# Attention and two feed-forward layers on one core: layer 2 in blocks of 512 tokens over four PSUM banks, with its weights loaded in place

## The chip, the cores and the metric

The kernel runs on one core of a Trainium2 chip. The metric is the device time of one execution in microseconds (us). The engines are TensorE (PE; its weight loads have a row of their own, PEld), VectorE (DVE), ScalarE (ACT), GpSimd (POOL) and SyncE (SP), which here issues all DMAs.

## The reference

```python
def _attn_ref(q, k, v, f):                      # (4, 8, 576, 64) each, f (4, 8, 576)
    scores = (1 / sqrt(64)) * q @ k.T           # per batch and head
    cum = cumsum(log(clip(f, 1e-4, 1.0)))
    scores = where(causal, -1e9, scores + cum[:, None] - cum[None, :])
    attn = exp(scores - max(scores));  attn /= sum(attn) + 1e-9
    return attn @ v

def _moe_ref(x, w_in, w_out, alpha):            # layer 1: x (2304, 512), w_in (512, 2048), w_out (2048, 512)
    h = x @ w_in
    return (maximum(h, 0) + alpha * minimum(h, 0)) @ w_out

def _moe2_ref(x, w_in, w_out):                  # layer 2, same shapes
    h = x @ w_in
    return where(h >= 1, h, where(h <= -1, 0, (h + 1) ** 2 / 4)) @ w_out
```

The output of the attention, 2304 tokens by 512, goes through layer 1 and then layer 2. All is float32.

## The kernel before

**Precision.** Each matmul operand is split into a high part (a copy rounded to the fp32r type) and a low part (the rest). A product of two operands is three matmuls: high by high, high by low, low by high. So weights exist as w_hi and w_lo, x as x_hi and x_lo, the activated hidden values g as g_hi and g_lo. The high part is made by ACT with a Copy, the low part by a subtraction, of weights on DVE for even chunks and on POOL for odd ones, of x and g on POOL.

**Blocks.** A feed-forward block T works on some tokens, which are the moving columns of its matmuls. Blocks 1 to 8 (NBLK = 8) are layer 1: odd ones 256 tokens, even ones 320. Blocks 9 to 16 are layer 2, each 288 tokens (BLK). The 2048 hidden values are 16 chunks of 128 (FC), in two halves of 8 (HALF). A half is 8 hidden steps and 7 out steps. A hidden step makes one hidden chunk: 4 slices of x times 3 matmuls, 12 matmuls at L588 into one bank of ps_u. The out steps sum the half's 8 chunks of g into 4 pieces of the output, 96 matmuls at L602. So a half has 96 + 96 matmuls, and a block 384. A "unit" is one hidden chunk or one output piece; units alternate over the two banks of ps_u, and PE waits (semaphore unit_read) until the unit two before was read.

**Elementwise work of a layer-2 hidden unit.** DVE reads the bank twice (L806 into r_tmp, L807 into g_tmp); ACT squares g_tmp (L690); DVE adds r_tmp to it (L812, at the next unit's turn); ACT copies it to g_hi (L685); POOL makes g_lo (L916). The first output piece of the half is started with the first six chunks; its chunks 6 and 7 are made up for 36 matmuls after the out steps began. g_tmp and r_tmp are rings of four. An output unit is copied (L820) or added (L822) into y_sum by DVE.

**Order.** Layer 1 runs interleaved with the attention in an order written out by `layer1_steps`, up to block 7. Block 8 and block 9 are written out without attention; blocks 10 to 16 are a hardware loop (Fori).

**Weights of layer 2.** w_hi and w_lo hold one layer's weights, 16 chunks of 128 x 1024. Layer 1's raw weights were loaded to w_raw, which has the addresses of w_lo. The chunks of layer 2 are loaded into an area of their own of 8 chunks, w_stage2 (512 KB each, L474): the first eight after the attention's last store, in SP's order right behind block 8's x, the others when a chunk of the area has been split. The split of chunk c waits until block 8 no longer needs the old chunk c: for the first 8 chunks that is after the first half of block 8, for the others after block 8. `REFILL` and `refill_steps` put one split (L700 on ACT; L836 on DVE or L927 on POOL) at every second step of block 8's second half and, for the second 8 chunks, of block 9's first half.

**x and y.** Layer 1's y goes to a scratch tensor in DRAM (L459) and comes back as x_raw (L453), which has the addresses of x_lo; block 9's x is loaded after y of block 7 was stored and its split, two parts of 3 and 1 slices (L677 on ACT, L906 on POOL), comes at the end of block 8. Block T's y is one store of 576 KB (L463).

Of the kernel before, what the change touches and what calls it, by code (L numbers as in the profile page):

```python
# [45 lines left out]
BLK = S // 2  # L46
WIDTH = max(SPLIT_X, S - SPLIT_X, BLK)
# [81 lines left out]
W1_SEMS = 8  # L129
W1_FIRST = 8  # L130
STAGE2 = 8
# [38 lines left out]
REFILL = [[step for step in block_steps() if step[1] == half][::2] for half in range(2)]  # L170


def refill_steps(T):


    steps, before = [], None
    for step in block_steps():
        chunk = None
        if T == NBLK and before in REFILL[1]:
            chunk = FC + REFILL[1].index(before)  # L180
        if T == NBLK + 1 and before in REFILL[0]:
            chunk = FC + HALF + REFILL[0].index(before)
        steps.append((step, chunk))
        before = step
    return steps + [(None, FC + HALF - 1)] if T == NBLK else steps
# [109 lines left out]
def attention_feed_forward(nc, qk, v, f, w1, w2, alpha, out):  # L295
# [7 lines left out]
    with ExitStack() as ctx:  # L303
# [10 lines left out]
        w_lo = sb("w_lo", [P, FC, 2 * DM], F32R)  # L314
        x_hi = sb("x_hi", [P, KC, WIDTH], F32R)
# [3 lines left out]
        y_sum = sb("y_sum", [P, KC, WIDTH])  # L319
        alpha_sb = sb("alpha_sb", [P, FC])  # L320
        ident = sb("ident", [P, P])
        causal = sb("causal", [P, WIDE + P])
        half_col = sb("half_col", [P, 1])
# [9 lines left out]
        g_tmp = sb("g_tmp", [P, RING, WIDTH])  # L333


        with ExitStack() as late:
            w_stage2 = sb("w_stage2", [P, STAGE2, 2 * DM], scope=late)
            r_tmp = sb("r_tmp", [P, RING, BLK], scope=late)

# [37 lines left out]

        s_w1 = [sem(f"w1_in{j}") for j in range(W1_SEMS)]
        s_wst2 = [sem(f"w2_staged{j}") for j in range(STAGE2)]
        s_whi, s_wlo, s_wlo_pool = sem("w_hi_ready"), sem("w_lo_ready"), sem("w_lo_by_pool_ready")  # L380
        s_x_in = [sem(f"x_in{part}") for part in range(len(X_PARTS))]
        s_xhi = [sem(f"x_hi_ready{part}") for part in range(len(X_PARTS))]
# [14 lines left out]
        def width(T):  # L397

            return (SPLIT_X if T % 2 == 1 else S - SPLIT_X) if isinstance(T, int) and T <= NBLK else BLK

# [7 lines left out]
        def _(sp):  # L408
# [39 lines left out]
            def load_x2(T):  # L448
                for part in range(len(X_PARTS)):
                    x_raw_free(T, part)  # L450
                    sp.wait_ge(s_stored, 16 * (T - NBLK + 1))
                    k0, k1 = X_PARTS[part]
                    sp.dma_start(x_raw[:, k0:k1, 0:BLK],  # L453
                                 y_dram[:, k0:k1, bass.ds(BLK * T - BLK * (NBLK + 1), BLK)]).then_inc(s_x_in[part], 16)

# [5 lines left out]
            def store_y2(T):  # L461
                sp.wait_ge(s_ufree, UNITS * T + UNITS)
                sp.dma_start(out[bass.ds(T - (NBLK + 1), 1), :, :, :].rearrange("a p k s -> (a p) k s"),  # L463
                             y_sum[:, :, 0:BLK]).then_inc(s_stored, 16)

            def load_w1(c):
                if c >= W1_SEMS:
                    sp.wait_ge(s_whi, c - W1_SEMS + 1)
                sp.dma_start(w_raw[:, c, :], w1[c, :, :]).then_inc(s_w1[c % W1_SEMS], 16)
# [48 lines left out]
            with sp.Fori(NBLK + 2, 2 * NBLK) as T:  # L518
                load_x2(T + 1)
                store_y2(T)  # L520
            store_y2(2 * NBLK)
            sp.wait_ge(s_stored, 16 * (2 * NBLK))
# [3 lines left out]
        def _(pe):  # L526
# [47 lines left out]
            def block_step(T, step, fresh=None):  # L574

                (kind, half, i), n = step, width(T)
                if kind == "hidden":
                    fc, u = half * HALF + i, unit_of(half, kind, i)
                    pe.wait_ge(s_ufree, UNITS * T + u - 1)
                    if fresh is not None:  # L580
                        w_low_wait(pe, fresh + fc)
                    for k in range(KC):
# [4 lines left out]
                        for w, x in ((w_hi, x_hi), (w_hi, x_lo), (w_lo, x_hi)):  # L587
                            last = nc.tensor.matmul(ps_u[:, u % 2, 0:n], w[:, fc, P * k:P * k + P], x[:, k, 0:n],  # L588
                                                    start=(k == 0 and x is x_hi and w is w_hi),
                                                    stop=(k == KC - 1 and w is w_lo))  # L590
                    last.then_inc(s_u, 1)
                    return
                for m, c0, c1 in PIECES[i]:
                    u = unit_of(half, "out", m)
                    if c0 == 0:
                        pe.wait_ge(s_ufree, UNITS * T + u - 1)
                    for c in range(c0, c1):
# [3 lines left out]
                        for w, x in ((w_hi, g_hi), (w_hi, g_lo), (w_lo, g_hi)):  # L601
                            last = nc.tensor.matmul(ps_u[:, u % 2, 0:n], w[:, fc, DM + P * m:DM + P * m + P], x[:, c, 0:n],  # L602
                                                    start=(c == 0 and w is w_hi and x is g_hi),
                                                    stop=(c == HALF - 1 and w is w_lo))
# [20 lines left out]
            with pe.Fori(NBLK + 2, 2 * NBLK + 1) as T:  # L625
                for step in block_steps():
                    block_step(T, step)


        @block.scalar  # L630
        def _(act):
# [37 lines left out]
            def x_high(T, part):  # L669
# [3 lines left out]
                else:  # L673
                    act.wait_ge(s_x_in[part], 16 * T - 16)
                act.wait_ge(s_u, UNITS * T - KC)
                w = width(T)
                nc.scalar.activation(x_hi[:, k0:k1, 0:w], x_raw[:, k0:k1, 0:w], ACT.Copy).then_inc(s_xhi[part], 1)  # L677
# [5 lines left out]
            def g_high(T, fc):  # L683
                w = width(T)
                nc.scalar.activation(g_hi[:, fc % HALF, 0:w], g_tmp[:, fc % RING, 0:w], ACT.Copy).then_inc(s_ghi, 1)  # L685

            def square(T, u, fc):
                act.wait_ge(s_ufree, UNITS * T + u + 1)
                t = g_tmp[:, fc % RING, 0:BLK]
                nc.scalar.activation(t, t, ACT.Square, bias=half_col[:, 0:1], scale=0.5).then_inc(s_sq, 1)  # L690

            def w_high(c):
                if c < FC:
                    act.wait_ge(s_w1[c % W1_SEMS], 16 * (c // W1_SEMS + 1))
                    src = w_raw[:, c, :]
                else:
                    act.wait_ge(s_wst2[c % STAGE2], 16 * ((c - FC) // STAGE2 + 1))
                    act.wait_ge(s_u, UNITS * NBLK + (HALF + KC if c < FC + HALF else UNITS))
                    src = w_stage2[:, c % STAGE2, :]
                nc.scalar.activation(w_hi[:, c % FC, :], src, ACT.Copy).then_inc(s_whi, 1)  # L700
# [31 lines left out]
            for step in block_steps():  # L732
                if step in REFILL[1]:
                    w_high(FC + REFILL[1].index(step))
                layer1_step(NBLK, step)
            x_split(NBLK + 1)
            for step in block_steps():
                if step in REFILL[0]:
                    w_high(FC + HALF + REFILL[0].index(step))
                layer2_step(NBLK + 1, step)  # L740
            with act.Fori(NBLK + 2, 2 * NBLK + 1) as T:
                x_split(T)
                for step in block_steps():
                    layer2_step(T, step)


        @block.vector
        def _(dve):
# [43 lines left out]
            def layer1_hidden(T, u, fc):  # L792
                w = width(T)
                t, hid = g_tmp[:, fc % RING, 0:w], ps_u[:, u % 2, 0:w]
# [6 lines left out]
            def layer2_hidden(T, u, fc):  # L801
                t, r, hid = g_tmp[:, fc % RING, 0:BLK], r_tmp[:, fc % RING, :], ps_u[:, u % 2, 0:BLK]
# [6 lines left out]
                for c in range(fc - (fc % HALF > 0), fc + (fc % HALF == HALF - 1)):  # L809
                    dve.wait_ge(s_sq, FC * (T - 1 - NBLK) + c + 1)  # L810
                    t = g_tmp[:, c % RING, 0:BLK]
                    nc.vector.tensor_tensor(t, t, r_tmp[:, c % RING, :], ALU.add).then_inc(s_g, 1)  # L812

            def out_unit(T, u, half, m):
                dve.wait_ge(s_u, UNITS * T + u + 1)
                y, part = y_sum[:, m, 0:width(T)], ps_u[:, u % 2, 0:width(T)]
# [16 lines left out]
            def w_low(c):  # L833
                dve.wait_ge(s_whi, c + 1)
                src = w_raw[:, c, :] if c < FC else w_stage2[:, c % STAGE2, :]
                nc.vector.tensor_tensor(w_lo[:, c % FC, :], src, w_hi[:, c % FC, :].bitcast(F32),  # L836
# [39 lines left out]
            with dve.Fori(NBLK + 2, 2 * NBLK + 1) as T:  # L876
                for step in block_steps():
                    block_step(T, step, 2)


        @block.gpsimd
        def _(pool):
# [19 lines left out]
            def x_low(T, part):  # L902
                k0, k1 = X_PARTS[part]
                pool.wait_ge(s_xhi[part], T)
                w = width(T)
                nc.gpsimd.tensor_tensor(x_lo[:, k0:k1, 0:w], x_raw[:, k0:k1, 0:w], x_hi[:, k0:k1, 0:w].bitcast(F32),  # L906
# [6 lines left out]
            def g_low(T, fc):  # L913
                pool.wait_ge(s_ghi, FC * (T - 1) + fc + 1)
                w = width(T)
                nc.gpsimd.tensor_tensor(g_lo[:, fc % HALF, 0:w], g_tmp[:, fc % RING, 0:w], g_hi[:, fc % HALF, 0:w].bitcast(F32),  # L916
# [7 lines left out]
            def w_low(c):  # L924
                pool.wait_ge(s_whi, c + 1)
                src = w_raw[:, c, :] if c < FC else w_stage2[:, c % STAGE2, :]
                nc.gpsimd.tensor_tensor(w_lo[:, c % FC, :], src, w_hi[:, c % FC, :].bitcast(F32),  # L927
# [22 lines left out]
            for T in (NBLK, NBLK + 1):  # L950
                if T > NBLK:
                    x_split(T)
                for step, chunk in refill_steps(T):
                    if chunk is not None and low_by_pool(chunk):
                        w_low(chunk)
                    if step is not None:
                        block_step(T, step)
            with pool.Fori(NBLK + 2, 2 * NBLK + 1) as T:
# [42 lines left out]
```

## Time and profile before

| | us |
|---|---|
| median of 3 runs | 1063.58 (1062.74 to 1064.62) |
| the profiled execution | 1065.21 |
| its span, first to last instruction | 1063.3 |
| PE busy | 1011.9 (95%) |
| DVE busy | 657.2 (62%) |
| POOL busy | 543.1 (51%) |
| ACT busy | 494.6 (47%) |
| mean granted TensorE clock | 0.995 |

Matmuls are pipelined, so the busy time of one is longer than the distance to the next; the price of a matmul in a stream is the distance from start to start. L12 is line 12 of the kernel before. A granted clock of 1.00 is TensorE's 2.4 GHz level.

### The profile page before, as it was taken

The numbers are of one execution on the slowest core, as the hardware profiler recorded it, in microseconds if no ns is written. First come the engines' busy times: TensorE is split into PE (matmuls) and PEld (weight loads), VectorE is DVE, ScalarE is ACT, GpSimd is POOL, SyncE is SP. The second block draws the span as 40 slices with busy tenths as digits, with TensorE's granted clock in tenths as the row PEclk, the third lists the DMA queues.
The fourth block names the chain that finished last, engine by engine and source line by source line (L and its number), as shares of the span: only waits on it lengthen the run. The fifth ranks groups of instructions, "written<-read, shape, count | busy, mean of one in ns | idle before, by whom it ended". The sixth has DMA issues, their size and how long they took to land.

```text
span 1063.3 us, 21007 instructions
## 1 busy us (share of the span) xinstructions
PE 1011.9 (95%) x7505; PEld 997.0 (94%) x7505; DVE 657.2 (62%) x1656; ACT 494.6 (47%) x1156; POOL 543.1 (51%) x601
## 2 busy tenths in 40 slices
PE   3569999999999999999999998999999999999998
PEld 2469999999999999999999998999999999999998
DVE  6787866765675666667666357655555555555554
ACT  6757665555665555654554144433332323232332
POOL 4868865566764675656575256532323323232322
PEclk9989999999999999999999999999999999999999
DMA  5552232322232332322321514010000000000000
GB/s 168 173 184 59 82 111 68 86 80 73 84 95 64 93 94 63 117 68 61 104 70 38 187 52 154 2 46 14 31 22 22 22 22 22 22 22 22 22 22 22
DMA packets 44696, 73.51 MB, mean 69 GB/s; under 512 B 4496, under 2 KB 32208, under 8 KB 44624
## 3 DMA queue, kind: packets, MB, share of 16 engines
q1 hardware_dynamic: 44624, 72.57, 22.0%
q8 instruction: 42, 0.69, 0.3%
q14 instruction: 30, 0.25, 0.1%
HBM read 58.78 MB, written 13.78 MB: 68 GB/s over the span
## 4 chain that ended last, share of the span: by engine, by line
PE 84%; DVE 9%; issue 3%; POOL 2%; ACT 1%; DMA 1%; SPq 0%; DVEq 0%; ACTq 0%
PE ps_u L602 37%; PE ps_u L588 34%; PE ps_o L569 5%; PE ps_t L556 4%; DVE qk_hi L756 3%; PE ps_s L540 2%; PE ps_s L543 2%; POOL prob L899 1%; DVE pt_lo L783 1%; DVE g_tmp L797 1%; DVE g_tmp L799 1%; DVE w_lo L836 1%; DVE rden L777 1%; DVE g_tmp L812 0%; DMA alpha_sb<-alpha 0%
## 5 line engine op out<-in xcount | busy, mean ns | idle before, releaser
L916 POOL TENSOR_TENSOR g_lo<-g_tmp,g_hi 128x288 fp32r<-128x288 f32 (+2 forms) x256 | 212.4, 835 | 343.1 <-ACT g_hi L685 342.9
L588 PE MATMUL ps_u<-x_hi,w_hi 128*128 128x288 f32 (+2 forms) x1024 | 307.4, 300 | 4.3 <-DVE g_tmp L807 2.9
L602 PE MATMUL ps_u<-g_hi,w_hi 128*128 128x288 f32 (+2 forms) x1024 | 306.2, 299 | 2.2 <-POOL g_lo L916 2.2
L588 PE MATMUL ps_u<-x_lo,w_hi 128*128 128x288 f32 (+2 forms) x1024 | 303.4, 296 | 0.0
L588 PE MATMUL ps_u<-x_hi,w_lo 128*128 128x288 f32 (+2 forms) x1024 | 303.1, 296 | 0.0
L602 PE MATMUL ps_u<-g_hi,w_lo 128*128 128x288 f32 (+2 forms) x1024 | 302.3, 295 | 0.0
L602 PE MATMUL ps_u<-g_lo,w_hi 128*128 128x288 f32 (+2 forms) x1024 | 302.2, 295 | 0.0
L588 PEld LDWEIGHTS ps_u<-x_hi,w_hi 128*128 128x128 f32 x1024 | 194.4, 190 | 6.9 <-DVE g_tmp L807 3.1
L602 PEld LDWEIGHTS ps_u<-g_hi,w_hi 128*128 128x128 f32 x1024 | 193.0, 188 | 3.5 <-POOL g_lo L916 2.5
L588 PEld LDWEIGHTS ps_u<-x_lo,w_hi 128*128 128x128 f32 x1024 | 194.6, 190 | 0.8
L588 PEld LDWEIGHTS ps_u<-x_hi,w_lo 128*128 128x128 f32 x1024 | 194.3, 190 | 0.0
L602 PEld LDWEIGHTS ps_u<-g_lo,w_hi 128*128 128x128 f32 x1024 | 193.2, 189 | 0.5
L602 PEld LDWEIGHTS ps_u<-g_hi,w_lo 128*128 128x128 f32 x1024 | 192.8, 188 | 0.0
L690 ACT ACTIVATE g_tmp<-g_tmp,half_col 128x288 f32<-128x288 f32 x128 | 68.8, 538 | 235.2 <-DVE g_tmp L807 235.2
L899 POOL TENSOR_TENSOR prob<-prob,rden 128x576 f32<-128x576 f32 (+4 forms) x160 | 125.1, 807 | 68.8 <-DVE rden L779 68.8
L685 ACT ACTIVATE g_hi<-g_tmp 128x288 fp32r<-128x288 f32 (+2 forms) x256 | 111.7, 441 | 89.1 <-DVE g_tmp L799 67.6
L888 POOL TENSOR_TENSOR k_ex<-qk_raw,qk_hi 64x576 fp32r<-64x576 f32 (+2 forms) x64 | 80.6, 1260 | 70.6 <-ACT qk_hi L639 70.6
L772 DVE CUSTOM_DVE_ANT_0 prob<-ps_s,causal 128x576 f32<-128x576 f32 (+4 forms) x160 | 84.7, 538 | 45.7 <-issue 45.3
L653 ACT ACTIVATE prob<-prob,nmax 128x576 f32<-128x576 f32 (+4 forms) x160 | 95.6, 598 | 24.0 <-DVE nmax L772 23.2
L659 ACT ACTIVATE pt_hi<-ps_t 128x384 fp32r<-128x384 f32 (+1 forms) x128 | 63.1, 500 | 82.0 <-PE ps_t L556 72.2
L812 DVE TENSOR_TENSOR g_tmp<-g_tmp,r_tmp 128x288 f32<-128x288 f32 x128 | 94.2, 745 | 0.0
L822 DVE TENSOR_TENSOR y_sum<-ps_u,y_sum 128x288 f32<-128x288 f32 (+2 forms) x64 | 29.2, 456 | 100.8 <-PE ps_u L602 100.3
(60 smaller groups left out, 1441.0 us busy)
## 6 DMA issues: line engine op xcount, KB each, us to landing
qk_raw<-qk SPq DMA_DIRECT2D x48, 384.0 KB, 3.4
w_raw<-w SPq DMA_DIRECT2D x16, 512.0 KB, 4.7
w_stage<-w SPq DMA_DIRECT2D x16, 512.0 KB, 6.0
v_raw<-v SPq DMA_DIRECT2D x32, 160.0 KB, 2.6
y<-y_sum SPq DMA_DIRECT2D x8, 576.0 KB, 3.3
qk_raw<-qk SPq DMA_DIRECT2D x8, 448.0 KB, 3.4
x_raw<-y_scratch SPq DMA_DIRECT2D x8, 432.0 KB, 3.5
y_scratch<-y_sum SPq DMA_DIRECT2D x4, 640.0 KB, 4.7
```

Of the source, the lines that this page charges most:

```text
L569: last = nc.tensor.matmul(ps_o[:, n % 2, o0:o0 + w], v_st[:, n % 2, kt, :], part[:, G % 2, at:at + w], start=(kt == kts[0] and part is pt_ ...
L588: last = nc.tensor.matmul(ps_u[:, u % 2, 0:n], w[:, fc, P * k:P * k + P], x[:, k, 0:n], start=(k == 0 and x is x_hi and w is w_hi), stop=( ...
L602: last = nc.tensor.matmul(ps_u[:, u % 2, 0:n], w[:, fc, DM + P * m:DM + P * m + P], x[:, c, 0:n], start=(c == 0 and w is w_hi and x is g_h ...
L653: nc.scalar.activation(t, t, ACT.Exp, bias=nmax[:, buf, at:at + 1], scale=-1.0, accum_out=rsum[:, buf, at:at + 1]).then_inc(s_exp, 1)
L659: nc.scalar.activation(pt_hi[:, G % 2, c0:c1], ps_t[:, G % 2, c0:c1], ACT.Copy).then_inc(s_pthi, 1)
L685: nc.scalar.activation(g_hi[:, fc % HALF, 0:w], g_tmp[:, fc % RING, 0:w], ACT.Copy).then_inc(s_ghi, 1)
L690: nc.scalar.activation(t, t, ACT.Square, bias=half_col[:, 0:1], scale=0.5).then_inc(s_sq, 1)
L772: nc.vector.tensor_tensor_reduce(out=t, in0=sc, in1=mask, scale=-SCALE, scalar=3.0e38, op0=ALU.add, op1=ALU.min, accum_out=nmax[:, buf, at ...
L812: nc.vector.tensor_tensor(t, t, r_tmp[:, c % RING, :], ALU.add).then_inc(s_g, 1)
L888: nc.gpsimd.tensor_tensor(k_ex[0:D, buf, 0:shape.kw], qk_raw[0:D, buf, shape.k_at:shape.k_at + shape.kw], qk_hi[0:D, buf, shape.k_at:shape ...
L899: last = nc.gpsimd.tensor_tensor(t, t, rden[:, buf, at:at + 1].to_broadcast([P, KEYS[at]]), ALU.mult)
L916: nc.gpsimd.tensor_tensor(g_lo[:, fc % HALF, 0:w], g_tmp[:, fc % RING, 0:w], g_hi[:, fc % HALF, 0:w].bitcast(F32), ALU.subtract).then_inc( ...
```

## The change

Layer 2 is cut into 5 blocks instead of 8: four of 512 tokens (BLK2) and one of 256 (LAST2), numbered 9 to 13 (END). Block 9 stays written out, 10 to 12 are the loop, 13 is written out.

- Its units go round four banks: units 0 and 1 of each four in ps_u, 2 and 3 in ps_s (the attention's). From block 9's fifth unit on, PE waits for the unit four before.
- Its tensors are its own: g2_hi and g2_lo lie over layer 1's x and g, and x2_hi, x2_raw and x2_lo, y2_sum, g2_tmp and r_tmp over the attention's buffers.
- Its weights are loaded to w_raw in place, no longer to w_stage2. A load therefore waits for block 8's first half (chunks 0 to 7) or for its end (8 to 15). The splits, still in pairs of ACT and DVE or POOL, are one at each step from hidden step 6 of block 8's second half, and from hidden step 7 of block 9's first half.
- Block 9's x is loaded once y of blocks 1 and 2 is stored (in SP's order it comes behind block 7's store), and is split at the first out step of block 8's first half.
- The output is one tensor of 2304 columns; block T's store is 1 MB, and the last block's is four stores of 128 KB, each behind its own output piece.

```diff
-REFILL = [[step for step in block_steps() if step[1] == half][::2] for half in range(2)]
-def refill_steps(T):
...
+SPLIT_AT = (HALF - 1, HALF - 2)
+X2_SPLIT = ("out", 0, 0)
+def split_step(T, step):
+
+    kind, half, i = step
+    at = (HALF if kind == "out" else 0) + i - SPLIT_AT[half]
+    if T == NBLK + 1 - half and 0 <= at < HALF:
+        return at + FC + HALF * (1 - half)
+    return None
...
+        def unit_bank(T, u):
+
+            if isinstance(T, int) and T <= NBLK or u % 4 < 2:
+                return ps_u[:, u % 2, 0:width(T)]
+            return ps_s[:, u % 2, 0:width(T)]
+
+        def units_back(T, u):
+
+            return 1 if isinstance(T, int) and T <= NBLK + (u < 4) else 3
...
+            def store_last():
+                t0 = BLK2 * (END - (NBLK + 1))
+                for m in range(KC):
+                    sp.wait_ge(s_ufree, UNITS * END + UNITS - KC + m + 1)
+                    sp.dma_start(out[:, m, t0:t0 + LAST2], y2_sum[:, m, 0:LAST2]).then_inc(s_stored, 16)
...
             def load_w2(c):
-                if c >= STAGE2:
-                    w_low_wait(sp, FC + c - STAGE2)
-                sp.dma_start(w_stage2[:, c % STAGE2, :], w2[c, :, :]).then_inc(s_wst2[c % STAGE2], 16)
+
+                sp.wait_ge(s_u, UNITS * NBLK + (HALF + KC if c < HALF else UNITS))
+                sp.wait_ge(s_whi, FC + c - W_SEMS + 1)
+                sp.dma_start(w_raw[:, c, :], w2[c, :, :]).then_inc(s_w[c % W_SEMS], 16)
...
-            for c in range(STAGE2):
-                load_w2(c)
             store_y1(NBLK - 1)
             load_x2(NBLK + 1)
-            for c in range(STAGE2, FC):
+            for c in range(HALF):
                 load_w2(c)
             store_y1(NBLK)
+            for c in range(HALF, FC):
+                load_w2(c)
             load_x2(NBLK + 2)
             store_y2(NBLK + 1)
...
-                    pe.wait_ge(s_ufree, UNITS * T + u - 1)
+                    pe.wait_ge(s_ufree, UNITS * T + u - units_back(T, u))
...
             for step in block_steps():
-                if step in REFILL[1]:
-                    w_high(FC + REFILL[1].index(step))
+                if split_step(NBLK, step) is not None:
+                    w_high(split_step(NBLK, step))
+                if step == X2_SPLIT:
+                    x_split(NBLK + 1)
                 layer1_step(NBLK, step)
-            x_split(NBLK + 1)
...
             for T in (NBLK, NBLK + 1):
-                for step, chunk in refill_steps(T):
+                for step in block_steps():
+                    block_step(T, step, 1 if T <= NBLK else 2)
+                    chunk = split_step(T, step)
                     if chunk is not None and not low_by_pool(chunk):
                         w_low(chunk)
-                    if step is not None:
-                        block_step(T, step, 1 if T <= NBLK else 2)
```

## Rows read from the trace of the kernel before

**Rows 1.** The page, chain that ended last: share of the span by engine.
```profile
PE 84%; DVE 9%; issue 3%; POOL 2%; ACT 1%; DMA 1%; SPq 0%; DVEq 0%; ACTq 0%
```

**Rows 2.** That chain in order of time, merged: start us, us, what.
```profile
586.29 3.35 DMA x_raw<-x_scratch
...
618.26 14.45 PE ps_u L588 x96
...
646.80 4.75 PE ps_u L588 x36
...
665.91 2.36 POOL w_lo L927
...
677.86 12.65 PE ps_u L588 x96
...
703.25 12.65 PE ps_u L588 x96
...
1059.09 0.46 DVE y_sum L822
```

**Rows 3.** Timeline of PE and its weight loads: start us, us, instruction.
```profile
354.51 0.39 PE L543 MATMUL ps_s<-k_ex,q_ex 66*128 66x512 f32 x1
354.74 0.31 PE L602 MATMUL ps_u<-g_hi,w_hi 128*128 128x320 f32 x1
...
510.17 0.34 PE L569 MATMUL ps_o<-pt_hi,v_st 128*128 128x384 f32 x1
510.34 0.34 PE L569 MATMUL ps_o<-pt_lo,v_st 128*128 128x384 f32 x1
...
584.43 0.28 PE L602 MATMUL ps_u<-g_hi,w_lo 128*128 128x256 f32 x1
...
586.22 0.28 PE L602 MATMUL ps_u<-g_hi,w_lo 128*128 128x256 f32 x1
...
799.81 0.29 PE L602 MATMUL ps_u<-g_lo,w_hi 128*128 128x288 f32 x1
799.82 0.19 PEld L602 LDWEIGHTS ps_u<-g_hi,w_lo 128*128 128x128 f32 x1
...
802.97 0.29 PE L602 MATMUL ps_u<-g_lo,w_hi 128*128 128x288 f32 x1
```

**Rows 4.** Timeline of DVE and of POOL in a layer-2 hidden phase.
```profile
838.77 0.45 DVE L807 TENSOR_SCALAR g_tmp<-ps_u 128x288 f32<-128x288 f32 x1
839.14 0.80 DVE L812 TENSOR_TENSOR g_tmp<-g_tmp,r_tmp 128x288 f32<-128x288 f32 x1
...
838.82 0.81 POOL L916 TENSOR_TENSOR g_lo<-g_tmp,g_hi 128x288 fp32r<-128x288 f32 x1 [0.87 <-ACT g_hi L685]
840.50 0.81 POOL L916 TENSOR_TENSOR g_lo<-g_tmp,g_hi 128x288 fp32r<-128x288 f32 x1 [0.87 <-ACT g_hi L685]
...
843.85 0.81 POOL L916 TENSOR_TENSOR g_lo<-g_tmp,g_hi 128x288 fp32r<-128x288 f32 x1 [0.87 <-ACT g_hi L685]
```

**Rows 5.** Groups by line, shapes apart: count, busy us, mean ns, idle before.
```profile
L783 DVE TENSOR_TENSOR pt_lo<-ps_t,pt_hi 128x512 fp32r<-128x512 f32 x8 | 5.5, 684 | 0.6 <-ACT pt_hi L659 0.4
...
L906 POOL TENSOR_TENSOR x_lo<-x_raw,x_hi 128x864 fp32r<-128x864 f32 x5 | 10.3, 2054 | 4.6 <-ACT x_hi L677 4.6
...
L677 ACT ACTIVATE x_hi<-x_raw 128x864 fp32r<-128x864 f32 x6 | 5.6, 926 | 7.2 <-DMA x_raw<-y_scratch 7.2
```

**Rows 6.** DMA issues (count, KB each, us to landing); last, tile w_stage.
```profile
y<-y_sum SPq DMA_DIRECT2D x8, 576.0 KB, 3.3
...
x_raw<-x_scratch SPq DMA_DIRECT2D x4, 160.0 KB, 2.3
...
DMA to landing us min/median/max: 3.5/6.0/10.2
```

**Rows 7.** Windows: length, busy by engine (count), granted clock, DMA share, GB/s.
```profile
595.00:597.00 2.00, 2.00 (x16) 2.00 (x15) 1.04 (x2) 0.71 (x2) 0.88 (x1) 1.00 1.03 420
...
703.20:1059.10 355.90, 355.86 (x2689) 355.10 (x2687) 189.50 (x393) 114.74 (x236) 106.83 (x124) 1.00 0.07 22
```

More of the change, by code:

```diff
@@ L45 @@
 NBLK = 2 * B
-BLK = S // 2
-WIDTH = max(SPLIT_X, S - SPLIT_X, BLK)
+WIDTH = max(SPLIT_X, S - SPLIT_X)
+BLK2 = 4 * P
+NBLK2 = (B * S + BLK2 - 1) // BLK2
+LAST2 = B * S - BLK2 * (NBLK2 - 1)
+END = NBLK + NBLK2
 UNITS = 2 * (HALF + KC)
@@ L314, in attention_feed_forward @@
         w_lo = sb("w_lo", [P, FC, 2 * DM], F32R)
+        alpha_sb = sb("alpha_sb", [P, FC])
+        ident = sb("ident", [P, P])
+        causal = sb("causal", [P, WIDE + P])
+        half_col = sb("half_col", [P, 1])
+        with ExitStack() as late:
+            g2_hi = sb("g2_hi", [P, HALF, BLK2], F32R, scope=late)
+            g2_lo = sb("g2_lo", [P, HALF, BLK2], F32R, scope=late)
         x_hi = sb("x_hi", [P, KC, WIDTH], F32R)
@@ L586, in block_step @@
                                     pe.wait_ge(s_xlo[part], T)
-                        for w, x in ((w_hi, x_hi), (w_hi, x_lo), (w_lo, x_hi)):
-                            last = nc.tensor.matmul(ps_u[:, u % 2, 0:n], w[:, fc, P * k:P * k + P], x[:, k, 0:n],
-                                                    start=(k == 0 and x is x_hi and w is w_hi),
+                        for w, x in ((w_hi, xh), (w_hi, xl), (w_lo, xh)):
+                            last = nc.tensor.matmul(unit_bank(T, u), w[:, fc, P * k:P * k + P], x[:, k, 0:n],
+                                                    start=(k == 0 and x is xh and w is w_hi),
                                                     stop=(k == KC - 1 and w is w_lo))
@@ L600, in block_step @@
                             pe.wait_ge(s_glo, FC * T + fc + 1)
-                        for w, x in ((w_hi, g_hi), (w_hi, g_lo), (w_lo, g_hi)):
-                            last = nc.tensor.matmul(ps_u[:, u % 2, 0:n], w[:, fc, DM + P * m:DM + P * m + P], x[:, c, 0:n],
-                                                    start=(c == 0 and w is w_hi and x is g_hi),
+                        for w, x in ((w_hi, gh), (w_hi, gl), (w_lo, gh)):
+                            last = nc.tensor.matmul(unit_bank(T, u), w[:, fc, DM + P * m:DM + P * m + P], x[:, c, 0:n],
+                                                    start=(c == 0 and w is w_hi and x is gh),
                                                     stop=(c == HALF - 1 and w is w_lo))
@@ L624, in _ @@
                     block_step(T, step, FC if T > NBLK else None)
-            with pe.Fori(NBLK + 2, 2 * NBLK + 1) as T:
+            with pe.Fori(NBLK + 2, END) as T:
                 for step in block_steps():
                     block_step(T, step)
+            for step in block_steps():
+                block_step(END, step)
         @block.scalar
@@ L673, in x_high @@
                 else:
[L674 to L677, printed above, removed]
+                    first_layer = isinstance(T, int) and T <= NBLK
+                    act.wait_ge(s_x_in[part] if first_layer else s_x2_in[part], 16 * T - (16 if first_layer else 16 * NBLK))
+                if not (isinstance(T, int) and T == NBLK + 1):
+                    act.wait_ge(s_u, UNITS * T - KC)
+                (xh, _, xr), w = x_of(T), width(T)
+                nc.scalar.activation(xh[:, k0:k1, 0:w], xr[:, k0:k1, 0:w], ACT.Copy).then_inc(s_xhi[part], 1)
             def x_split(T):
@@ L744, in _ @@
                     layer2_step(T, step)
+            x_split(END)
+            for step in block_steps():
+                layer2_step(END, step)
         @block.vector
@@ L950, in _ @@
             for T in (NBLK, NBLK + 1):
-                if T > NBLK:
-                    x_split(T)
-                for step, chunk in refill_steps(T):
+                for step in block_steps():
+                    if T == NBLK and step == X2_SPLIT:
+                        x_split(NBLK + 1)
+                    block_step(T, step)
+                    chunk = split_step(T, step)
                     if chunk is not None and low_by_pool(chunk):
                         w_low(chunk)
-                    if step is not None:
-                        block_step(T, step)
-            with pool.Fori(NBLK + 2, 2 * NBLK + 1) as T:
+            with pool.Fori(NBLK + 2, END) as T:
                 x_split(T)
@@ L961, in _ @@
                     block_step(T, step)
+            x_split(END)
+            for step in block_steps():
+                block_step(END, step)
 def kernel(q, k, v, f, moe_w_in, moe_w_out, moe_alpha, moe2_w_in, moe2_w_out):
```

130 lines of the change are left out of this document (65 added, 65 removed).

## The prediction

> **What bounds the kernel now.** I read the page first: the chain that ended last lies on TensorE (PE) for 84% of the span [rows 1]. The chain in order of time then shows the end of the kernel in runs of 96 matmuls, four to a block [rows 2]: layer 1's last block (T = 8) ends at 646.80, the first block of layer 2 (T = 9) at 703.25, and seven more blocks of layer 2 follow without a gap until 1059.09. One of those takes (1059.09 - 703.25) / 7 = 50.83 us for 384 matmuls of 288 columns, 132.4 ns each. The windows show 355.86 of 355.90 us of PE busy there, at a granted clock of 1.00, the 2.4 GHz level [rows 7]. So nothing but the number and the price of matmuls counts after 703. Two holes lie ahead of it. The first half of T = 9 takes 677.86 - 646.80 = 31.06 us where the second takes 703.25 - 677.86 = 25.4, 5.6 us lost; the chain leaves PE there, and one of its pieces is a w_lo subtraction on GpSimd (POOL) [rows 2]. And T = 8 starts late, for the last two heads of its x: their load takes 3.35 us [rows 2].
>
> **Step 1, fewer and wider matmuls.** Layer 2 has 8 x 384 = 3072 matmuls of 288 columns; after, 4 blocks x 384 = 1536 of 512 and 384 of 256. The columns are the same in sum, so the gain is only what a matmul costs above its columns. Start to start, from runs of equal matmuls [rows 3]: 256 columns (1.79 us over 15) 119.3 ns; 288 (3.16 over 24) 131.7; the 384-column pair of L569 170, the last of 24 pairs that show 170 or 180 and average 174.6. At 2.4 GHz the columns are 106.7, 120 and 160, so the surcharge is 12 to 15 ns. For 512 there is L543: 354.51 to 354.74, 230 ns; of its 32 instances 21 show that and 8 show 240. Below: 131.7 + 224 / 2.4 = 225 ns. Above: all in proportion, 131.7 x 512 / 288 = 234. I take 228: the nearest full-height matmul is the 384 pair, and 174.6 + 128 / 2.4 = 227.9, just under L543's 230 (it has 66 rows and changes the operands). After: 1536 x 0.228 = 350.2, and 384 x 0.1195 = 45.9, together 396.1 us. Before: 8 x 50.83 = 406.7. **-10.6 us** (-15.2 to -1.4).
>
> The gap between matmuls that the rows show at 288 columns is 131.7 ns [rows 3]. The Trainium skill, TensorE: Matmul & The Clock Gate, section Back-to-back issue gap, has N / 2.4 + 2.5 ns, which is 122.5 here; the trace does not agree. By it a 512-column matmul would be an estimated 215.8 ns; the sum above uses none of this.
>
> **Step 2, the seam between the layers.** Now, half of W2 (8 chunks) is split in T = 9, one chunk between every two hidden steps, on engines that have no time for it. In the chain, POOL's w_lo at 665.91 holds the next g_lo for 2.36 us [rows 2]. After, the first half's chunks are split from hidden step 6 of T = 8's second half on, the second half's from hidden step 7 of T = 9 on, mostly in the out steps, where DVE has only four sums. Is there room? T = 8's second half starts at 618.26 [rows 2], and by step 4 at 617.2. All 8 loads wait for that moment, since w_raw is w_lo's space. SP then issues them, 4.2 MB; at the 420 GB/s of [rows 7] they take 10 us, the slowest of before landed after 10.2 us [rows 6], so the last is in by about 630. A matmul of T = 8 takes 28.54 / 192 = 149 ns [rows 2], a step 1.8 us; ACT comes to chunk 0 after step 5, about 629, and to the others from 634. If the first load is late, ACT stands with g_high of step 6 behind it; it would have to land 12 us after issue, and the weights' last use ahead has over 7 us more. POOL's four chunks at 2.4 us [rows 2] end by 645, T = 9 starts at 645.7. In T = 9 the loads go out at 646 and are asked for at 646 + 7 x 2.74 = 665. On SP they stand behind the store of T = 8's y, which waits only for the last sum. T = 9's x is loaded behind the store of T = 7's y, at 592, and lands before 600. Its split, 1536 + 512 columns, costs POOL 3.5 + 1.3 us (2.05 for 864 columns [rows 5] against 0.81 for 288 [rows 4], so 2.15 ns a column), ACT 1.5 + 0.6, in the out steps of T = 8's first half, 604 to 618, where both stand idle; had they no such hole, it would be those 4.8 us. So the 5.6 us go: **-5.6 us** (-5.6 to -2.5, if half of it stays as late splits).
>
> **Step 3, does the elementwise work keep up at 512?** A hidden unit costs DVE two reads of PSUM and a two-input sum, ACT a square and a copy, POOL g_lo. In the steady state the sum L812 waits for POOL: POOL runs 838.82 to 839.63, the sum starts 839.14 and ends 839.94, 0.31 after POOL [rows 4]. That makes a ring: the sum's last 0.31, then 0.56 with g_high in it until POOL starts, g_lo 0.81, together 1.68 us, as POOL's 838.82 to 840.50 shows [rows 4]. PE's unit is 12 x 0.1317 = 1.58, so today the ring falls 0.1 us behind at each unit and is saved by the end of the half. At 512 columns: sum 0.54 (0.31 plus 224 columns at about 1.05 ns, the rate by which L783 takes 0.68 for 512 [rows 5]), 0.75 with g_high (ACT takes 0.93 for 864 columns [rows 5], 0.83 ns for each above 288), g_lo 0.81 + 224 x 2.15 ns = 1.29: 2.58 us, against PE's 12 x 0.228 = 2.74. It keeps up: **0**. The other end, everything in proportion, is 1.68 x 512 / 288 = 2.99. The last block, 256 wide, has a ring of 1.55 against 1.43. There the first late thing is g_lo of chunk 5, which PE asks for 15 matmuls into the out steps: for the third block after T = 9 that is 703.25 + 2.75 x 50.83 + 15 x 0.132 = 845.0 [rows 2], and POOL is done at 844.66 [rows 4], 0.4 early; the last block loses most of that. **+0.3 us** (0 to 1). Four banks instead of two give PE room for two more units, and shift nothing here.
>
> What the rows show is a sum that ends a fixed time after POOL's instruction, not one that runs slower. The Trainium skill, SBUF — State Buffer, section SBUF: two separate sides, says that VectorE with two SBUF inputs and GpSimd take an exclusive lock for a whole instruction; the trace agrees. The rule speaks against wider instructions, each of which is locked out for longer.
>
> **Step 4, the small ends.** At T = 8's start eight 512 KB loads of w_stage are issued right behind the x load of 160 KB; the median of such x loads is 2.3 [rows 6], this one took 3.35 [rows 2]. They are gone from there: **-1.0 us** (-1.2 to 0). At the end, 576 KB in one store took 3.3 us [rows 6]; now the last piece is 128 KB, 2.2 us by the line through 576 and 160 KB: **-1.1 us** (-1.5 to 0). DVE's last sum is 32 columns shorter, nothing.
>
> **The sum.** -10.6 - 5.6 + 0.3 - 1.0 - 1.1 = -18.0 us. The profiled execution took 1065.2 (span 1063.3), so it would be 1047.2; the median of the runs is 1.6 lower, 1063.6, and gives 1045.6.
>
> **The rivals.**
> A. *The surcharge grows with the columns.* Then 512 costs 234 ns, step 1 is worth 1.4, and the time is 1054.8. For it: L543's 230 to 240. Against: at 384 columns 174.6, below the 175.6 of proportion, and the last pair's 170. 13 in 100.
> B. *The ring sets the pace.* At 2.99 us it loses 0.25 a unit, 2.0 a half, of which some 0.6 is slack ahead of chunk 5; 1.4 x 8 halves = 11 us, 1057. Against it: each term of the ring has a row, and POOL's fixed part is not scaled. 8 in 100.
> C. *Half of the seam's loss stays*, as late splits of T = 9's weights or a late first chunk: +3 us, 1048.5. 10 in 100.
> D. *Wide matmuls hide their weight load.* At 256 to 384 columns the gap is below the 190 ns that a weight load is busy [rows 3], at 512 it is above; the surcharge could vanish. Then 512 costs 213.3, step 1 gives 33, and the time is 1023. Against it: L543's 230. 4 in 100. (By the Trainium skill's TensorE: Matmul & The Clock Gate, same section as at step 1, it would be an estimated 215.8 ns and much the same time.)
> E. *Slower.* If POOL's g_lo kept DVE from its PSUM reads too, nothing would overlap: 0.61 + 0.61 + 0.69 on DVE (0.37 from L807 to L812 and 0.45 alone [rows 4], each plus 224 columns) and 1.29 on POOL, 3.20 us a unit against 2.74; 3.7 a half less 0.6, times 8, is 25 us, 1070. It decides from 3.1 us a unit on. Against it: L807 keeps its 0.45 beside a running POOL [rows 4]. 3 in 100.
> F. *No change*: the in-place loads come so late that they cost what the rest gives, 18 us; 2 in 100.
> My forecast has the other 60; its own range is 1042 to 1049.
>
> **How the numbers follow.** About 0.2% (2 us) is what a measurement of this kernel can tell from no change. Faster: all but E and F, 0.95; same 0.02, slower 0.03. The range 1041 to 1054 holds the forecast, C, and half of A and B, 80 in 100.
>
> **What would show it.** In the profile after, layer 2's runs of 96 should last 96 x 0.228 = 21.9 us in the wide blocks and 11.5 in the last one; 22.5 would be A, 20.5 D, and out runs longer than hidden runs B or E. T = 9's first half should equal its second within 0.5 us. POOL's g_lo should be 1.29 us and come every 2.74. If PE waits for g_lo or for a unit's read, step 3 was wrong; if it waits for w_lo, or ACT for a load of w_raw, step 2. The most likely error is the price of the 512-column matmul: 1 ns is 1.5 us.

## The result, and the profile after

The changed kernel takes 1055.32 us (median of 4 runs, 1054.91 to 1056.1), the kernel before 1063.43 in the same comparison: ratio 0.9923, 95% interval 0.9906 to 0.9941. That is 8.1 us less where 18.0 were forecast, and above the stated range, which ended at 1054. The profiled executions differ by 9.9 us (1065.21 and 1055.34), the spans by 9.8 (1063.3 and 1053.5); the profiled run of before lay 1.8 above its median, the one of after at it.

The chain of the changed kernel in order of time, from block 8 (T = 8) on; it answers to [rows 2]:

```profile
589.29 0.48 ACT x_hi L720
...
590.76 13.02 PE ps_u L627 x87
...
631.94 14.22 PE ps_u L641 x96
646.16 5.60 PE ps_u L627 x24
...
668.57 11.20 PE ps_u L641 x48
...
690.97 5.60 PE ps_u L627 x24
...
1004.56 2.88 PE ps_u L627 x24
...
1016.09 5.89 PE ps_u L641 x48
1021.98 5.76 PE ps_s L641 x48
...
1050.95 0.42 DVE y_sum L865
```

Layer 2 begins at 646.16 and the chain stays on PE until 1050.93. The hole of 5.6 us is gone: block 9's first half takes 690.97 - 646.16 = 44.81 us, its second 44.79. But 24 wide matmuls take 5.60 us, 233.3 ns each, where 228 was forecast. The windows of the same kernel (length, then busy us and count of PE, PEld, DVE, ACT, POOL, then granted clock), first block 9's second half, then the last block, answer to [rows 7]:

```profile
690.97:735.76 44.79, 44.79 (x193) 36.03 (x193) 17.96 (x28) 12.08 (x18) 15.05 (x10) 1.00 0.08 24
...
1004.56:1050.93 46.37, 46.36 (x385) 45.98 (x383) 25.58 (x56) 14.46 (x32) 11.68 (x16) 1.00 0.09 33
```

The clock is at its 2.4 GHz level throughout, and a hidden run (with DVE, ACT and POOL at work) costs what an out run does (when they rest). So neither the clock nor the other engines seem to make the 233.3; experiment 6 tests it. The elementwise ring, in the timeline of a wide block; it answers to [rows 4]:

```profile
834.41 0.68 DVE L849 TENSOR_SCALAR g_tmp<-ps_s 128x512 f32<-128x512 f32 x1
835.01 0.68 DVE L854 TENSOR_TENSOR g_tmp<-g_tmp,r_tmp 128x512 f32<-128x512 f32 x1
...
833.65 1.29 POOL L960 TENSOR_TENSOR g_lo<-g_tmp,g_hi 128x512 fp32r<-128x512 f32 x1 [19.73 <-ACT g_hi L728]
836.45 1.30 POOL L960 TENSOR_TENSOR g_lo<-g_tmp,g_hi 128x512 fp32r<-128x512 f32 x1 [1.50 <-ACT g_hi L728]
```

POOL's g_lo takes the forecast 1.29 us and comes every 2.80, which is PE's unit of 12 x 233.3 ns, with 1.50 us idle between. DVE's sum has a median of 0.68 us over layer 2 where it had 0.80 [rows 4], and in the wide blocks PE waits for neither engine: POOL now runs at PE's pace.

### The profile page after: what moved, and what is told of

Same layout as the page of the kernel before. It is cut to its first block, busy times and chain, and to the rows that moved or that the text cites. A ratio compares the mean times of both kernels' runs of the same rounds, so it can differ in the third digit from the quotient of the medians.

```text
span 1053.5 us, 17715 instructions
## 1 busy us (share of the span) xinstructions
PE 1009.5 (96%) x6353; PEld 925.3 (88%) x6353; DVE 611.0 (58%) x1488; ACT 467.1 (44%) x1054; POOL 534.4 (51%) x547
## 4 chain that ended last, share of the span: by engine, by line
PE 87%; DVE 8%; issue 2%; POOL 1%; ACT 1%; DMA 1%; SPq 0%; DVEq 0%; ACTq 0%
PE ps_u L641 29%; PE ps_u L627 25%; PE ps_s L641 10%; PE ps_s L627 10%; PE ps_o L606 5%; PE ps_t L593 4%; DVE qk_hi L797 3%; PE ps_s L577 2%; PE ps_s L580 2%; POOL prob L943 1%; DVE pt_lo L824 1%; DVE g_tmp L838 1%; DVE g_tmp L840 1%; DVE w_lo L878 1%; DVE rden L818 1%
## 5 line engine op out<-in xcount | busy, mean ns | idle before, releaser
L960 POOL TENSOR_TENSOR g_lo<-g_tmp,g_hi 128x256 fp32r<-128x256 f32 (+2 forms) x208 | 200.7, 970 | 347.4 <-ACT g_hi L728 347.3
L627 PE MATMUL ps_u<-x_hi,w_hi 128*128 128x256 f32 (+2 forms) x672 | 215.6, 321 | 1.0 <-POOL x_lo L950 0.7
L641 PE MATMUL ps_u<-g_hi,w_hi 128*128 128x256 f32 (+2 forms) x672 | 213.8, 318 | 0.0
L627 PE MATMUL ps_u<-x_lo,w_hi 128*128 128x256 f32 (+2 forms) x672 | 212.2, 316 | 0.0
L627 PE MATMUL ps_u<-x_hi,w_lo 128*128 128x256 f32 (+2 forms) x672 | 211.4, 315 | 0.0
L641 PE MATMUL ps_u<-g_lo,w_hi 128*128 128x256 f32 (+2 forms) x672 | 211.2, 314 | 0.0
L641 PE MATMUL ps_u<-g_hi,w_lo 128*128 128x256 f32 (+2 forms) x672 | 210.4, 313 | 0.0
L728 ACT ACTIVATE g_hi<-g_tmp 128x256 fp32r<-128x256 f32 (+2 forms) x208 | 102.3, 492 | 85.8 <-DVE g_tmp L840 80.7
L627 PEld LDWEIGHTS ps_u<-x_hi,w_lo 128*128 128x128 f32 x672 | 127.4, 190 | 5.7
L577 PE MATMUL ps_s<-qk_hi 128*128 128x384 f32 (+4 forms) x192 | 68.1, 364 | 21.3 <-DVE qk_hi L797 13.7
```

The lines of the kernel that those rows point to most:

```text
L577: nc.tensor.matmul(ps_s[:, bank, 0:w], qk_hi[:, n % 2, shape.q_at + cols.start:shape.q_at + cols.stop], qk_hi[:, n % 2, shape.k_at + k0:sh ...
L627: last = nc.tensor.matmul(unit_bank(T, u), w[:, fc, P * k:P * k + P], x[:, k, 0:n], start=(k == 0 and x is xh and w is w_hi), stop=(k == K ...
L641: last = nc.tensor.matmul(unit_bank(T, u), w[:, fc, DM + P * m:DM + P * m + P], x[:, c, 0:n], start=(c == 0 and w is w_hi and x is gh), st ...
L728: nc.scalar.activation(gh[:, fc % HALF, 0:w], gt[:, fc % RING, 0:w], ACT.Copy).then_inc(s_ghi, 1)
L960: nc.gpsimd.tensor_tensor(gl[:, fc % HALF, 0:w], gt[:, fc % RING, 0:w], gh[:, fc % HALF, 0:w].bitcast(F32), ALU.subtract).then_inc(s_glo, 1)
```

## The experiments

All ratios are against the kernel before, run on the same chip in turn. "Difference" below is how far the moving operand's start lies behind the weights' start, modulo 256 bytes.

**1. Which part gave what.** Layer 2 in 8 blocks of 288 tokens again, all else as changed.

```diff
-BLK2 = 4 * P
+BLK2 = 288
```

> The changed kernel with layer 2 in 8 blocks of 288 tokens, as before the change; splits, banks, loads in place and the last stores stay as changed. If a matmul costs in proportion to its columns (131.7 at 288, 233.3 at 512), the width is worth 0 to 2 us and this takes 1055.3 to 1057.3. If the surcharge is fixed, as the prediction had it, the width is worth about 9 to 11 us and this takes 1064 or more. Layer 2's first half stays without a hole in both.

Measured: 1057.02 us, ratio 0.9931 (0.9917 to 0.9945). So the wide blocks are worth 1 to 2 us against this kernel, and the rest of the change 6 to 7. The chain of this kernel:

```profile
645.75 3.18 PE ps_u L627 x24
...
684.17 6.61 PE ps_u L641 x48
...
709.83 6.35 PE ps_u L641 x48
...
1052.58 0.46 DVE y_sum L865
```

A 24 takes 3.17 us, 132.2 ns a matmul, and layer 2 takes 406.8 us where the changed kernel takes 404.8. The hole at the seam is down to some 0.6 us at 288 columns too (0.3 in each half of block 9): the new places of the splits removed it, not the width (the four banks stayed in this run). The forecast's fixed surcharge, which wanted 1064 here, does not hold in this kernel.

Even the 2.0 us between 406.8 and 404.8 need not be the width's. With 288 columns a slice of x or g is 1152 bytes, 4.5 x 256, so every second slice stands 128 bytes off, at a difference of 224 instead of 96. The kernel's 132.2 ns are 0.5 above the 131.7 of a 288-column stream at 96 (experiment 6), which is 1.6 us over 3072 matmuls, and the hole is 0.6. That the slices at 224 cost the 0.5 was not tested: no stream of 288 columns ran there.

**2. A middle width.**

```diff
-BLK2 = 4 * P
+BLK2 = 3 * P
```

> The changed kernel with layer 2 in 6 blocks of 384 tokens, none shorter. By the pairs of 384-column matmuls before (174.6 ns) layer 2 takes 2304 x 174.6 = 402.3 us against 404.8: 1052.8. In strict proportion to 512's 0.4557 ns a column it is 403.1, 1053.6. By a fixed surcharge it would be slower than 512 wide, by about 3 us.

Measured: 1056.8 us, ratio 0.9931 (0.9917 to 0.9944), 3 to 4 us above the first two figures and 1.5 above the changed kernel (2.2 in layer 2, by the chains), where the fixed surcharge wanted about 3. None of the three names it. The chain shows why, 4.24 us for 24 matmuls:

```profile
712.83 4.24 PE ps_u L627 x24
```

That is 176.7 ns, while the same width took 174.6 on average in the attention before. One width, two prices, though the attention's matmuls also differ in kind; that the price is not a function of the columns alone is shown by the streams below.

**3. The splits back among the hidden steps.**

```diff
-SPLIT_AT = (HALF - 1, HALF - 2)
+SPLIT_AT = (0, HALF - 2)
```

> The changed kernel with the second half of layer 2's weights split one at each hidden step of block 9's first half, from the first on, as before the change but at 512 columns and four banks. If it is the splits among the hidden steps that cost 5.6 us at the seam before, a hole of 2 to 6 us comes back (1057 to 1061). If the wider unit and the two more banks leave room for them, the hole is under 1 us and the time within 1 us of 1055.3.

Measured: 1058.85 us, ratio 0.995 (0.9934 to 0.9965). In its chain block 9's first half runs from 645.65 to 694.56, 48.9 us against 44.8: a hole of 4.1 us. The chain passes over the weight subtraction and the g_lo behind it:

```profile
664.44 2.31 DVE w_lo L878
...
671.30 2.32 DVE w_lo L878
...
678.40 2.56 POOL g_lo L960 x2
...
694.56 5.60 PE ps_u L627 x24
```

With [rows 2] and experiment 1 this shows the splits among the hidden steps as the cause of the hole. Here ACT also asks for the first chunk while its load is just being issued, and what share of the 4.1 is the load's was not taken apart.

**4. Two banks' worth of lead.**

```diff
-            return 1 if isinstance(T, int) and T <= NBLK + (u < 4) else 3
+            return 1
```

> The changed kernel with PE allowed only as far ahead as two banks allow (it waits for the unit two before, in all of layer 2; the units still go round four banks). If the elementwise ring keeps up with PE (2.58 us a unit against 2.80), nothing changes: 1055.3 within 1 us. If the two more banks hide a lag of VectorE, holes open at unit starts, up to 0.3 us a unit, and it is 5 us or more slower.

Measured: 1055.02 us, ratio 0.9907 (0.9891 to 0.9924), the same as the changed kernel. The third and fourth bank are worth nothing here.

**5. Matmuls alone.** Streams of 96, nothing else on the core; the kernel leaves out the whole computation. In all but the last each matmul loads weights anew from one of eight places:

```diff
+            for n in WIDTHS:
+                for i in range(N):
+                    nc.tensor.matmul(ps_width[:, 0:n], w[:, i % 8, :], x[:, i % 4, 0:n], start=(i == 0), stop=(i == N - 1))
```

> This kernel leaves out the whole computation and stores zeros. TensorE alone runs streams of 96 matmuls without a wait, each with its own weight load: fp32r at 512, 128, 192, 256, 288, 320, 352, 384, 416, 448, 480, 496 and 512 columns into one bank; then 512 columns over four banks, bf16 at 512 and at 288 columns, fp32r with a stationary operand of 64 columns, with 64 rows, and with one weight and one moving operand throughout. Theory 1, the surcharge above the columns grows with the columns for fp32r: 288 costs 131.7 ns, 384 about 175, 512 about 233.3 ns in every fp32r stream, and bf16 at 512 costs about 216. Theory 2, the 233.3 belongs to something else of layer 2 (its four banks, the other engines' reads, the two kinds of operands): 512 columns into one bank cost 226 to 228 here, and the four-bank stream differs. Theory 3, the weight load does it: the stream with 64 stationary columns is nearer to 213.3 ns than the others.

Its chain, behind the width sweep (four banks; bf16 at 288; 64 stationary columns; 64 rows; one weight throughout), all 512 columns but the second:

```profile
231.42 21.76 PE ps_banks L73 x96
...
273.91 11.76 PE ps_kind L77 x96
285.67 22.08 PE ps_kind L79 x96
307.75 22.02 PE ps_kind L81 x96
329.77 21.98 PE ps_kind L83 x96
```

In the width sweep 256, 288 and 384 columns take 120.0, 131.7 and 173.3 ns. 512 columns of fp32r take 226.7 ns here, within 1.3 of the forecast's 228 and 6.6 below the kernel. That speaks for theory 2, something about layer 2. Four banks are not it, and neither a narrower nor a shorter stationary operand comes near 213.3 (the narrower one takes 230; why is open). The bf16 stream at 288 columns takes 11.76 / 96 = 122.5 ns, 9 less than fp32r. The Trainium skill, TensorE: Matmul & The Clock Gate, section Back-to-back issue gap, gives N / 2.4 + 2.5 ns for the gap of a matmul taken alone, which makes an estimated 122.5 for that width; the bf16 stream agrees, the fp32r stream (131.7) does not.

**6. The same streams on layer 2's addresses.** w_hi, w_lo, g2 and x2 laid out as in the changed kernel, for example

```diff
+            for fc, k in fck:
+                for w, x in ((w_hi, x2_hi), (w_hi, x2_lo), (w_lo, x2_hi)):
+                    M(ps_a[:, 0:512], w[:, fc, P * k:P * k + P], x[:, k, 0:512], start=True, stop=True)
```

> This kernel leaves out the computation and stores zeros. TensorE alone runs streams of 96 matmuls on operands that lie as in layer 2 after the change (w_hi and w_lo of 64 KB a partition each, g2_hi and g2_lo, x2_hi and x2_lo behind them), one bank, no waits: layer 2's own order of three, (w_hi, x_hi), (w_hi, x_lo), (w_lo, x_hi), which in the changed kernel's trace shows 238, 231, 231 ns in turn where the streams before showed 227 throughout; then each pair alone, other orders of the three, other widths, and weights from one small area. Theory 1, the extra 6.5 ns come from which operands are read together (the weight load of the next matmul beside the moving read of this one) or from their places: the first stream repeats 238, 231, 231, and some of the others do not. Theory 2, they come from the rest of the kernel (other engines, semaphores, four banks): every 512-column stream here takes 227.

The chain: the pattern above, later (w_hi, x2_hi) alone, at the end weights from 4 KB only, and between them 384 and 288 columns.

```profile
78.83 22.40 PE ps_a L89 x96
...
123.63 22.40 PE ps_a L95 x96
...
302.83 16.96 PE ps_a L119 x96
319.79 12.64 PE ps_a L122 x96
...
398.83 22.40 PE ps_a L136 x96
```

The first stream is left out: its first dozen matmuls stand about 427 ns apart, though the profile gives a granted clock of 1.00 there. Behind it all 13 streams of 512 columns take 233.3 ns, whatever the pair or the order. With no other engine at work the price of the kernel is back, so it belongs to the operands' layout, not to the other engines. At 288 columns (131.7) this layout costs nothing, at 384 (176.7) 3.3 ns.

**7. Which property of the addresses.** The first guess was the operand's own alignment. Ahead of g2_hi lie alpha_sb, ident, causal and half_col, 64 + 512 + 2304 + 4 bytes, rounded up to 2912: g2 and x2 start 32 bytes past a multiple of 64.

```diff
-        half_col = sb("half_col", [P, 1])
+        half_col = sb("half_col", [P, 16])
```

> This kernel leaves out the computation and stores zeros. TensorE alone runs streams of 96 matmuls. In the layout run every 512-column stream took 233.3 ns whatever the pair, in the first streams run 226.8; what differs is where the moving operand starts: there 0 bytes past a multiple of 64, here 32 (a 4-byte column, half_col, lies ahead of g2_hi and x2_hi). The streams: 512 columns with the moving operand's start 0, 0, 4, 8, 16, 32, 48, 64, 96, 128, 160 and 192 bytes past a multiple of 64; then the weights 32 and 64 bytes past it, both 32; then 256, 288, 320, 384, 448 and 480 columns 32 bytes past it; then a tensor 144 KB further on, 0 and 32 bytes past it. Theory 1, the start of the moving operand: 226.8 at 0, 64, 128 and 192 bytes, 233.3 at 32, 96 and 160, and the far tensor the same; 288 and 320 columns keep 131.7 and 146.7, 384 goes from 173.4 to 176.7. Theory 2, the distance in memory or the region: the far tensor takes 233.3 at 0, and the near one 226.8 at every start.

> The changed kernel with half_col 16 columns wide instead of 1, so that g2_hi, g2_lo, x2_hi and x2_lo start on a multiple of 64 bytes; nothing else. If the start of the moving operand is the cause, layer 2's 1536 wide matmuls fall from 233.3 to 227 ns, 10 us less: 1045.3. If not, 1055.3.

> The kernel before with the same edit; there x_hi and x_lo start on a multiple of 64 bytes already, g_hi and g_lo 32 past one. By the streams, 288 columns cost the same at either, so nothing should change in layer 2's matmuls but for the 12.75 us of an out run against 12.65 of a hidden one: 1063.4, at best 1.5 us less.

The aligned kernels: 1054.12 us, ratio 0.9902 (0.9887 to 0.9917), and 24 matmuls still take 5.60 us; the kernel before with this edit 1065.79, ratio 1.0012 (1.0003 to 1.0021), about 1.3 us slower where nothing or a gain was expected. There g moved from a difference of 96 to 128, and a stream of 288 columns at 128 takes 133.3 ns (experiment 8); the out runs of the kernel before take 12.75 and 12.83 us in turn, these 12.81 and 12.91:

```profile
777.62 12.65 PE ps_u L588 x96
790.27 12.81 PE ps_u L602 x96
```

The guess is wrong. The streams' chain says what is right. In order: operand 0, 4, 64 and 128 bytes on; then the weights 32 bytes on with the operand at 0; both 32 on; the far tensor at 0 and at 32.

```profile
38.93 21.76 PE ps_a L70 x96
60.69 22.74 PE ps_a L72 x96
...
172.54 21.99 PE ps_a L82 x96
...
216.92 22.40 PE ps_a L86 x96
...
284.20 22.39 PE ps_a L92 x96
...
328.99 21.81 PE ps_a L96 x96
...
446.81 21.76 PE ps_a L110 x96
468.57 22.40 PE ps_a L112 x96
```

Moving the operand against the weights by 4 bytes costs 10 ns a matmul, and moving the weights by 32 costs 6.6, but moving both by 32 costs nothing once the stream runs (226.7 behind its first matmuls). A multiple of 64 is no cure (128 takes 233.3), and distance as such no harm. What counts is where the two lie relative to each other.

**8. The difference modulo 256, in streams and in both kernels.** With 48 columns the tensors ahead take 3072 bytes, 12 x 256, instead of 2912 (difference 96) or 2944 (128).

```diff
-        half_col = sb("half_col", [P, 1])
+        half_col = sb("half_col", [P, 48])
```

> This kernel leaves out the computation and stores zeros. TensorE alone runs streams of 96 matmuls; what varies is how far the moving operand starts behind the weights, modulo 256 bytes (their difference), since the streams before took 226.8 at difference 0 only, also where both were shifted by 32 bytes, and 228.9 to 236.7 at 4 to 192. Streams: 512 columns at 0, 80, 112, 144, 176, 208, 224, 240, 252, 256 and 512 bytes, then both shifted by 64 and by 128, then weights 64 and operand 320; then 256, 288 and 384 columns at 0, 8, 16, 64, 96, 128 and 192. Theory 1, it is the difference modulo 256: 226.7 at 0, 256, 512 and wherever both are shifted, 229 or more elsewhere. Theory 2, the rule is another (modulo 512 or 2048, or the exact addresses): 233 at 256.

> The changed kernel with half_col 48 columns wide, so that g2_hi, g2_lo, x2_hi and x2_lo lie a multiple of 256 bytes behind w_hi and w_lo (in the changed kernel the difference is 96, in the aligned one 128 modulo 256). Theory 1: the 1536 wide matmuls take 227 instead of 233.3 ns, 10 us less than the changed kernel, 1045. Theory 2: 233.3, 1055.

> The kernel before with the same edit; there x lies at difference 0 already and g at 96. At 288 columns difference 0 took 131.7 and difference 32 took 133.4 ns. Theory 1: layer 2's out runs of 96 go from 12.75 to 12.65 us, some 1.6 us in all, 1062. Otherwise 1063.5 to 1064.5.

The streams' chain; first 512 columns at differences 0, 80, 112, 144, 240 and 256, then 256 columns at 0 and at 192:

```profile
39.40 21.76 PE ps_a L69 x96
61.16 22.19 PE ps_a L71 x96
83.34 21.76 PE ps_a L73 x96
105.11 22.40 PE ps_a L75 x96
...
194.83 21.77 PE ps_a L83 x96
...
238.66 21.76 PE ps_a L87 x96
...
347.56 11.51 PE ps_a L97 x96
...
416.01 10.91 PE ps_a L109 x96
```

Differences 0, 256 and 512 (226.7) are cheap alike, also with both shifted; so are 112 and 240 (226.7), which theory 1 had not allowed. 144, 176, 208 and 224 take 233 to 235, and 252 takes 230. At 256 columns the order is another: 120 ns at 0 and 113.6 at 192.

And the kernel: **1043.91 us**, ratio 0.9804 (0.9791 to 0.9817), the fastest of all and 11.4 us below the changed kernel's 1055.32. The two were timed in comparisons of their own; the ratios are 1.2 points apart, 12.7 us, while the chains, read next, give 10.2 us in layer 2:

```profile
651.56 5.44 PE ps_s L627 x24
...
994.28 2.87 PE ps_u L627 x24
```

5.44 us for 24 is 226.7 ns. The wide blocks take 994.28 - 646.09 = 348.2 us against 358.4 in the changed kernel: 10.2 us less, 6.6 ns for each of the 1536 matmuls. The kernel before with the same edit takes 1063.18, ratio 0.9987 (0.9978 to 0.9996). Its out runs fall from 12.75 and 12.83 us to 12.67 and 12.76:

```profile
777.95 12.64 PE ps_u L588 x96
790.59 12.67 PE ps_u L602 x96
```

That is about 1 us in all, and the time agrees (0.4 to 2.3 by the interval). So width and placement go together: the placement alone gives the 288-column kernel 1 to 2 us, the width alone at most 2 us (experiment 1), and the placement under the wide blocks some 10.

## Why the prediction was wrong, by its steps

| step | forecast | measured, from the two chains |
|---|---|---|
| 1, fewer and wider matmuls, with the last block of step 3 | -10.6 + 0.3 | 404.8 against 406.7: -1.9 |
| 2, the seam | -5.6 | -5.6 |
| 3, the ring | 0 | 0 |
| 4, T = 8's start | -1.0 | -0.4 (590.76 against 591.13) |
| not forecast: T = 8 itself | 0 | -0.3 (55.40 against 55.67) |
| 4, the end | -1.1 | -1.6 (2.1 against 3.8 us from the last sum's end) |
| sum | -18.0 | -9.8 in the span |

**Step 1 is the one that failed**, in the price "I take 228". In the changed kernel it is 233.3, and 5.33 ns on 1536 matmuls are 8.2 us, which is the miss in the span (9.8 less instead of 18.0). The prediction had named this price as its most likely error. In the medians 1.7 us more are missing, as the profiled run of before lay 1.8 above its median. The reasoning behind 228 was sound for a matmul with its operands well placed: the streams take 226.7, and the surcharge over the columns is 13.3 ns at 256, 384 and 512 columns alike at difference 0. With the operands so placed the kernel takes 1043.91, 21.0 us less than the kernel before in its comparison. What that reasoning left out is that the change also moves tensors. It puts four small ones, half_col with its 4 bytes among them, ahead of both x and g, where before they lay behind x. In the kernel before x_hi stood at difference 0 and g_hi at 96; in the changed one both stand at 96, and at 512 columns that costs 6.6 ns.

The trace of before did hold a hint. Its hidden runs take 12.65 us, its out runs, with g at 96, 12.75 and 12.83 in turn, some 12.68. Part of that is a short wait in mid-run, but 12 of the last 15 out runs begin with 48 matmuls at 133.3 ns and go on at 131.7 behind that wait. One such run, and two of its matmuls, 24 apart and 3.20 us:

```profile
792.23 12.75 PE ps_u L602 x96
...
792.07 0.30 PE L602 MATMUL ps_u<-g_hi,w_hi 128*128 128x288 f32 x1
...
795.27 0.30 PE L602 MATMUL ps_u<-g_hi,w_hi 128*128 128x288 f32 x1
```

The stretch from which the prediction took 131.7, 799.81 to 802.97 [rows 3], is the cheap end of this same run. With the placement at 0 all 15 begin at 131.7. So at 96 and 288 columns there are two prices at one difference; what decides between them was not found, and the stream at 96 showed only the lower one.

The one row at the right width, L543's 230 to 240, was nearer than the value drawn from it by correction.

**Rival A** named nearly the right time, 1054.8, by a mechanism that is refuted: the surcharge does not grow in proportion, since the same 512 columns take 226.7 ns once the difference is 0. It is the placement that made it look so. 384 columns, which A would have at 175.6, take 173.3 or 176.7.

**Step 2** holds with its size, and experiments 1 and 3 show its cause: where the splits stand. ACT came to chunk 0 at 630.02 (forecast 629), and the loads landed in 3.8 to 10.4 us. Rival C did not occur.

**Step 3** holds: g_lo 1.29 us, no wait in the wide blocks, and in the last block the first pair of out pieces took 5.89 and 5.90 us instead of 5.76, 0.3 in sum as forecast. That four banks shift nothing is shown by experiment 4. Rivals B and E are refuted: POOL idles 1.50 us in each unit, and out runs are no longer than hidden ones.

**Step 4** missed in both parts. The x load ahead of T = 8 was issued at 586.17 and ACT had it at 589.29, 3.1 us without the weight loads beside it against 3.35 with them; so those cost 0.25, not 1.0, and the median of 2.3 did not apply to it. Why this load takes 3.1 stays open. The end gave 0.5 more than forecast, since a 128 KB store lands in 1.7 us (median of the four), not in 2.2. That the start, T = 8 itself and the end together still give 2.3 us, near the 2.1 forecast, is luck.

**Rival D** (weight loads hidden, 1023) is refuted: no fp32r stream of 512 columns went below 226.7 ns. F did not occur.

## What to carry to other kernels

A diff that reorders tensor declarations changes addresses, and a price read from the trace of before holds for the addresses of before; look at what moved before carrying it over. When a kernel is bound by a dense stream of fp32r matmuls, make the bytes between the weights and the moving operand a multiple of 256, and a slice of the operand too, and time that against the layout as it is; here it was one number in a declaration and worth more than the whole change. It is a thing to try, not a rule for all widths: at 256 columns 192 was cheaper than 0. Split weights where the elementwise engines rest, not among the units they have to keep up with.

## What the runs showed of the hardware

The price of an fp32r matmul depends on where its moving operand lies relative to the weights: in the streams, at 512 columns, 226.7 ns at differences of 0, 112, 240, 256 and 512 bytes, 228.9 at 64, 233.3 at 32, 96, 128, 144 and 192, 236.9 at 4. The pattern depends on the width: at 288 columns 131.7 at 0, 64 and 96 and 133.3 at 32, 128 and 192; at 256 columns 120 at 0 and 113.6 at 192. The difference does not settle the price in every case, since the kernel before shows 133.3 as well as 131.7 at 96. The Trainium skill, SBUF — State Buffer, section Who interferes with whom, lists two independent read ports of TensorE, one for the moving operand and one for the weight load. Taken by itself that would let the two reads ignore each other's addresses; the measured 6.6 ns differ from it, and the measurement decides. Whether it is these two reads that meet is not shown; the runs show only that the price depends on both addresses together.
